# The lead of an attention and MoE kernel: other places for the first weight blocks and for the row scales

## The edit

Blocks 0 to 3 are cut in the odd steps of pairs 0 to 3, instead of blocks 0 to 5 in both steps of pairs 1 to 3. Blocks 4 and 5 are cut in the two steps of pair 4: ScalarE writes their high parts there, one in each step, and GpSimd both low parts at the end of the lead, behind the cut of v. In step (0, 1) ScalarE cuts the block after `cut_q` of the next head, and elsewhere where it did. SyncE loads block 6 in step (4, 0), and blocks 7 and 8 at the end of step (4, 1); before, these three were loaded in steps (3, 0), (3, 1) and (4, 0). On VectorE, the row scales of an even step come before the norm's sum and not after it, and the norm's gates (`phi_gates`) move from the odd step into the even one. Pair 0 keeps its order there.

```diff
@@ -312,8 +312,8 @@
             return 4 * n + 1 + ("E1", "E4", "O0", "O1").index(piece)
 
         def first_block(n, p):
-            k = 2 * n + p - 2
-            return k if 0 <= k < GV else None
+            k, even = divmod(2 * n + p - 1, 2)
+            return k if not even and 0 <= k < FIRST else None
 
         def qk_home(u):
             return qk_first if isinstance(u, int) and u % 2 and u < 2 * FIRST + 2 else qk_st
@@ -547,6 +547,9 @@
                 k = first_block(n, p - 1)
                 if k is not None:
                     stage_block(0, 0, k + NST)
+                if n == FIRST and p == 1:
+                    for k in (GV + 1, GV + 2):
+                        stage_block(0, 0, k)
 
             load_qk(0)
             sp.dma_start(beta_b[:, :], beta.partition_broadcast(P)).then_inc(ld_beta, DMA)
@@ -742,6 +745,8 @@
                         pool.memset(m_hl[j][:, :].bitcast(F32), 0.0).then_inc(m_zero, 1)
                 if n == FIRST and p == 1:
                     cut_v(n, 0)
+                    for k in (GV - 2, GV - 1):
+                        low_w(0, k)
 
             def step(n, p, old, turn, scoring, r, b, q, cut):
                 if turn:
@@ -1274,7 +1279,8 @@
                         high_w(0, k)
 
                 if p == 0:
-                    block()
+                    if n == FIRST:
+                        high_w(0, GV - 2)
                     cut_q(n, 1)
                     exp_tile(n, p, 0)
                     second_tail(n, p)
@@ -1295,9 +1301,12 @@
                         move_tile(n - 1, 1, QT - 1)
                     exp_tile(n, p, 0)
                     second_tail(n, p)
-                    block()
+                    if old:
+                        block()
                     exp_tile(n, p, 1)
                     cut_q(n + 1, 0)
+                    if not old:
+                        block()
                     odd_chunks(2 * n + 1, 0)
                     exp_tile(n, p, 2)
                     move_phi(n, 0)
@@ -1317,6 +1326,7 @@
                     cut_q(n + 1, 0)
                     odd_chunks(2 * n + 1, 0)
                     exp_tile(n, p, 2)
+                    high_w(0, GV - 1)
                     move_hi(n, p, "phi", 0, None)
                     move_hi(n, p, "head", 0, None)
                     move_hi(n, p, "phi", 1, None)
@@ -1684,15 +1694,17 @@
                     mask_tile(n, 1, 0)
                     if n == 0:
                         mask_tile(n, 1, 1)
-                    phi_norms(n)
                     if n >= 1:
                         row_scales(n, 1)
+                    phi_norms(n)
                     phi_inverses(n)
+                    if n >= 1:
+                        phi_gates(n)
                 elif n < FIRST:
                     if n >= 1:
                         mask_tile(n, p, 1)
-                    phi_gates(n)
                     if n == 0:
+                        phi_gates(n)
                         row_scales(n, p)
                     phi_scaled(n)
                     mask_tile(n, p, 2)
```

## What the kernel has to compute

```python
q, k, v: (4, 8, 576, 64)         # B, H, S, D; M_prev (4, 8, 64, 64), z_prev (4, 8, 64), beta (8)
a = softmax(causal(q @ k.T / 8)); a /= a.sum(-1) + 1e-9
local = a @ v
q_p = elu(q) + 1
mem_out = (q_p @ M_prev) / (q_p . z_prev + 1e-6)
attn = g * mem_out + (1 - g) * local            # g = sigmoid(beta), per head
x = attn as (2304, 512)
x = (sigmoid(x @ w_gate) * (x @ w_val)) @ w_out          # 512 -> 1536 -> 512
h = x @ w_in                                             # 512 -> 2048
out = (h * clip(h + 3, 0, 6) / 6) @ w_out2               # 2048 -> 512
```

## The kernel as it stood

| | before |
|---|---|
| measured, median of 3 (lowest, highest) | 1063.5 us (1062.13, 1063.52) |
| the profiled execution, and its span | 1061.97 us, 1060.2 us |
| PE busy in the span | 1039.2 us (98%) |
| DVE, ACT, POOL busy in the span | 710.3, 658.8, 541.1 us |
| from 50 to 80 us of the span: PE, DVE, ACT, POOL busy | 27.81, 27.24, 26.53, 28.31 us |
| from 90 to 130 us: PE, DVE, ACT, POOL busy | 39.72, 29.29, 31.87, 25.12 us |
| granted TensorE clock in all slices | 1.0 |

### Its profile

The page is one execution under the profiler, slowest core; times in us unless marked ns, Lnnn a source line. Parts: engine busy times, 40 slices in busy tenths (PEclk is TensorE's granted clock), DMA queues, the critical chain, the costliest instruction groups (busy, mean ns, idle before and its releaser), DMA issues.

```text
span 1060.2 us, 20632 instructions
## 1 busy us (share of the span) xinstructions
PE 1039.2 (98%) x6676; PEld 977.0 (92%) x6676; DVE 710.3 (67%) x1542; ACT 658.8 (62%) x1478; POOL 541.1 (51%) x594
## 2 busy tenths in 40 slices
PE   5999999999999999999999999999999999999998
PEld 4768999999999999999999999989888888889887
DVE  6986877877877877877746444765676656655553
ACT  5988777778777778877754433465556334543333
POOL 5997667568667668667536654168880101000000
PEclk9999999999999999999999999999999999999999
DMA  8553443442543442542224344444455444454411
GB/s 195 141 140 74 118 112 94 119 114 80 132 118 89 118 118 76 131 121 77 81 60 110 91 144 148 134 158 161 169 189 179 121 110 120 120 178 119 120 50 60
DMA packets 126350, 126.92 MB, mean 120 GB/s; under 512 B 12080, under 2 KB 92464, under 8 KB 126000
## 3 DMA queue, kind: packets, MB, share of 16 engines
q1 hardware_dynamic: 125968, 122.07, 41.4%
q10 hardware_dynamic: 288, 3.67, 0.9%
HBM read 106.30 MB, written 19.40 MB: 119 GB/s over the span
## 4 chain that ended last, share of the span: by engine, by line
PE 92%; ACT 3%; DVE 2%; issue 2%; POOL 1%; DMA 0%; SPq 0%; DVEq 0%; POOLq 0%; ACTq 0%
PE ps L835 87%; PE ps L879 4%; PE ps L892 1%; POOL prob L710 1%; ACT WG L1224 0%; DMA qk_st<-qk_t 0%; ACT h_gate L1387 0%; DVE Cb L1837 0%; ACT pt_hi L1196 0%; ACT L1241 0%; ACT L1387 0%; DVE h_val L1790 0%; DVE prob L1633 0%; ACT prob L1241 0%; DVE pt_lo L1573 0%
## 5 line engine op out<-in xcount | busy, mean ns | idle before, releaser
L835 PE MATMUL ps<-x_hi,WG 128*128 128x288 f32 x1536 | 322.0, 296 | 0.3 <-issue 0.2
L835 PEld LDWEIGHTS ps<-x_hi,WG 128*128 128x128 f32 x1536 | 250.6, 188 | 1.8 <-issue 1.0
L835 PE MATMUL ps<-x_lo,WG 128*128 128x288 f32 x768 | 226.2, 295 | 0.0
L835 PE MATMUL ps<-XC,WC 128*128 128x384 f32 x1008 | 202.1, 336 | 0.3 <-DVE Cb L1837 0.3
L835 PEld LDWEIGHTS ps<-XC,WC 128*128 128x128 f32 x1008 | 180.3, 188 | 15.2 <-issue 0.7
L673 POOL TENSOR_TENSOR WG<-stage,WG 128x512 fp32r<-128x512 f32 x96 | 124.7, 1317 | 91.2 <-ACT WG L1224 91.2
L835 PE MATMUL ps<-wo,G_hi 128*128 128x512 f32 x540 | 168.0, 392 | 0.0
L835 PE MATMUL ps<-h_hi,WO 128*128 128x288 f32 x768 | 164.8, 298 | 0.3 <-DVE Y L1810 0.2
L835 PEld LDWEIGHTS ps<-x_lo,WG 128*128 128x128 f32 x768 | 144.3, 188 | 0.5
L1837 DVE TENSOR_TENSOR Cb<-ps,Cb 128x384 f32<-128x384 f32 x168 | 89.1, 554 | 80.7 <-PE ps L835 79.2
L835 PEld LDWEIGHTS ps<-h_hi,WO 128*128 128x128 f32 x768 | 126.3, 188 | 1.5 <-DVE Y L1810 1.0
(11 more groups left out here) (143 smaller groups left out, 2053.6 us busy)
## 6 DMA issues: line engine op xcount, KB each, us to landing
WC<-w_in_parts SPq DMA_DIRECT2D x112, 256.0 KB, 2.7
stage<-w_out SPq DMA_DIRECT2D x64, 256.0 KB, 2.9
qk_st<-qk_t SPq DMA_DIRECT2D x54, 288.0 KB, 4.4
stage<-w_gate SPq DMA_DIRECT2D x48, 256.0 KB, 3.5
stage<-w_val SPq DMA_DIRECT2D x48, 256.0 KB, 2.9
w_in_parts<-WC SPq DMA_DIRECT2D x42, 256.0 KB, 2.0
qn_st<-q_n SPq DMA_DIRECT2D x16, 256.0 KB, 3.3
w_in_parts<-WC ACTq DMA_DIRECT2D x2, 1792.0 KB, 7.2
```

The lines of the kernel that those rows point to most:

```text
L835: return pe.matmul(o, l, r, start=start, stop=stop, skip_group_check=True)
```

## A guess before measuring

TensorE was taken to bound the kernel after 91 us and GpSimd to set the lead's period. Gains of 3 x 0.9 + 0.9 = 3.6 us, net 3.2 after costs, gave 1060.3 us, range 1058.4 to 1062.6.

## Timing with the edit

New time over old: 0.9982, so close to no change.

The changed kernel takes 1060.59 us, median of 17 runs (1058.92 to 1062.40), against 1062.48 us of the kernel before, median of 17 (1061.31 to 1063.52). The ratio is 0.9982 with a 95% interval of 0.9975 to 0.9989: 1.9 us less.

A forecast was written before the change was run, and what follows sets the result against it.

The forecast's parts named there:

- the scaling 0.9 us behind the last exp of the head before: In a pair of the lead, GpSimd scales rows at about 65.7 us and not at 66.90, 1.2 us earlier.
- GpSimd sets the period: In the lead, from 50.16 to 66.90 us, one pair, GpSimd idles about 1 us and so sets the period.
- the scales were late because they stood behind the norm's sum: Row scales ended at 66.70 us behind the norm's sum, which began at 64.97 after waiting 0.60 us for GpSimd's product.
- The sum: 0.9 us for each of pairs 1 to 3: Each of these pairs in the lead gets 0.9 us shorter, as VectorE's idle time limits what it keeps.
- the limit at VectorE's idle time: VectorE idles 1.35 us per pair; about 0.4 stays as a wait for the exp, so 0.9 us a pair.
- The sum: 0.9 us for the tail, from pair 4 to the first gate product: In pair 4, which had no block, the wait was 1.63 us, of which 0.9 is given back.
- The late landing of block 0: At the start, block 0 lands late and holds ScalarE over 1 us; with further delays 1064.5 us; slower had 0.06.
- The 0.4 us charged for the low part that is now made in step (0, 1): In step (0, 1) the low part of the block now cut there delays GpSimd by some 0.4 us net.
- The two low parts at the end of the lead: GpSimd idles 2.77 us before its next wait at the lead's end, which holds the two low parts of 1.26.
- only a shorter lead can move the end: After 91 us the kernel is TensorE's, 39.72 us busy between 90 and 130, so gains must come from the lead.

## Afterwards

### Why the prediction came out as it did

The prediction was 1060.3 us in a range of 1058.4 to 1062.6; the kernel took 1060.59 us. As a difference, 3.2 us less were forecast and 1.9 us were measured (1062.48 to 1060.59, ratio 0.9982, 0.9975 to 0.9989): the sign was right and for the most part the place, and the size was 1.7 times too large. The time came out closer than the difference, because the kernel before measured 1062.48 us over 17 runs and not the 1063.5 of the first three. A gain of over 0.2% had been given a chance of 0.70 and one within 0.2% only 0.24; 0.18% were measured, so the less likely of the two came, though the interval reaches to both sides of the bound.

**The main cause of the gain.** In an even step of the lead GpSimd multiplies phi by z, then made the low part of a weight block (1.27 us), and then, for the odd step, scales rows by numbers that VectorE makes in three small operations. Before, the scaling began 1.96 us after the product ended; after the change it begins 0.87 us after. GpSimd's cut of k for the next head stands behind the scaling, and TensorE's gap of 0.89 us ahead of that head's first scores is gone. The forecast had the scaling 0.9 us behind the last exp of the head before, and it is there (64.17 to 65.07 us). This took both halves of the change. With VectorE's new order alone it stayed 1.97 us after the product, the pair of heads grew from 16.75 to 17.03 us, and the kernel took 1061.98 us, a ratio of 0.9996 (0.9987 to 1.0005). With the blocks moved alone it was 1.63 us, the pair took 16.44 us and the kernel 1061.40 us, 0.9991 (0.9982 to 1.0000). The prediction had said that GpSimd sets the period; with the blocks moved alone GpSimd had 1.2 us less work in a pair (15.61 to 14.40) and the pair fell by 0.31 us only, so it is the waits through GpSimd that set it and not the amount of its work. With both parts the pair took 16.00 us. Over the lead from 33 us on, the traces give +0.16 us for the order, -0.53 for the blocks, and -1.71 for both together. The measured times alone can't tell this from a plain sum of two gains (0.4 and 1.0 us against 1.9), as each interval is some 1.5 to 2 us wide.

**Why they need each other.** The step of the prediction that said the scales were late because they stood behind the norm's sum named one of two causes. VectorE's first operation, an add on five numbers per row, takes 0.17 us alone, but when GpSimd's subtraction runs it ends with that subtraction: with the new order alone after 1.36 us beside a low part of 512 columns, and after 0.82 us in a run in which that low part was made in two halves of 256 columns, each time 0.03 or 0.04 us behind GpSimd's end. In that run the scaling began 1.42 us after the product and not 1.97. In the kernel before, the add at 65.71 took 0.50 us and ended at 66.21, and the low part at 66.17. The 0.73 us that GpSimd idled were the rest of VectorE's chain after GpSimd had itself let it go. So an earlier place in VectorE's order brings nothing to this wait while the low part stands there, and with the low part gone the norm's sum really is what stands ahead. The Trainium skill states on its page "SBUF — State Buffer", section "Who interferes with whom", that VectorE in a 2-port mode, which a `tensor_scalar` can enter, contends with GpSimd for a shared pair of ports, and "Whoever issues first gets the shared pair for the whole instruction". The traces agree that the later one waits to the end: with the new order alone the add of the other head began 0.26 us behind the start of GpSimd's low part of k (75.11 and 74.85 us) and ended 0.02 us behind its end. That the first to start wins is less clear for the add of 1.36 us: its start stands 0.06 us ahead of that of the low part of 1.27 us (65.11 and 65.17), while the product in front of the low part ran to 65.20.

**Why the order alone made the pair longer.** Early in each even step VectorE makes the scales of the other head. The new order brings that add from just ahead of GpSimd's low part of k (57.72 and 58.03 us) to just behind its start (58.05 and 57.78). Before, only the last of the three operations was held (1.24 us) and GpSimd then idled 0.24 us; with the new order the first is held (1.18 us) and GpSimd idles 0.73 us. The low part of k in the odd step also runs 1.81 us and not 1.41, beside VectorE's low part of q. The odd step's row scaling, 2.05 against 2.62 us, gives back 0.57: 0.49 + 0.40 - 0.57 = 0.32 us, and 0.28 were measured. The whole change has these longer waits and operations too (0.73 and 1.81 us), and its pair takes 16.00 us all the same.

**The sum: 0.9 us for each of pairs 1 to 3.** Measured 0.21, 0.75 and 0.70 us, 1.66 in place of 2.7. In pair 1 of the kernel before, TensorE's first scores of the next head ran on, and the gap of 0.9 us shows first in pair 2:

```profile
38.89 0.30 PE L835 MATMUL ps<-k_hi,q_s 128*128 128x128 f32 x1
...
56.17 0.30 PE L835 MATMUL ps<-k_hi,q_s 128*128 128x128 f32 x1 [0.90 <-issue]
```

That pair took 16.21 us before and had little to give. I read one pair in its steady state and took it three times. In pairs 2 and 3 the gain stops at 16.00 us. The forecast had put the limit at VectorE's idle time, about 0.9 us a pair; the size nearly fits, the reason not. With four fifths of VectorE's product of phi and the norm left out, 1.2 us of its work in a pair, the pair still took 15.99 us. With the product of q and the low part of k left out for four of five score tiles, 0.73 us of TensorE's busy time in a pair, it took 15.86.

**The sum: 0.9 us for the tail, from pair 4 to the first gate product.** Measured 0.05 us (8.47 to 8.42). GpSimd did start the row scaling sooner, after a wait of 0.93 us and not 1.63, and TensorE's wait for the cut of k fell from 1.61 to 0.56 us. A new wait of 0.68 us for VectorE's masked maxima took its place. The kernel before, then the changed one:

```profile
89.31 0.30 PE L835 MATMUL ps<-k_hi,q_s 128*128 128x128 f32 x1 [1.61 <-POOL k_lo L658]
```

```profile
86.94 0.30 PE L840 MATMUL ps<-k_hi,q_s 128*128 128x128 f32 x1 [0.56 <-POOL k_lo L661]
...
89.49 0.35 PE L840 MATMUL ps<-k_hi,q_s 128*128 128x256 f32 x1 [0.68 <-DVE nmax L1643]
```

With VectorE's new order alone the tail took 8.20 us and with the blocks moved alone 8.50, so the order shortens it by 0.27 us and the blocks that are now cut in it take most of that back. The high part of block 5 on ScalarE had no term in the sum and cost 0.21 us: with it moved into ScalarE's idle time, the tail took 8.21 us.

**The costs.** The late landing of block 0 was seen rightly as a risk, and it was covered (1.32 us of waiting inside an idle time of 1.77). The 0.4 us charged for the low part that is now made in step (0, 1) didn't show: from TensorE's products for the third score tile of the first head to the first products with v of step (1, 1) passed 23.46 us, and 23.53 before. The 0.33 us by which the lead's first mark lies later came in ahead of that. The two low parts at the end of the lead fit in GpSimd's idle time, as forecast: 1.45 us of it were left.

**Behind the lead.** The prediction said that only a shorter lead can move the end, as the kernel is TensorE's after it. The traces show 0.52 us gained behind the first gate product too, and it goes with VectorE's new order. From that product to VectorE's first copy of an output passed 30.63 us in the kernel before and 30.58 with the blocks moved alone, and 30.10 to 30.12 us in all six runs that have the new order, alone or with other changes. The order alone so loses 0.16 us in the lead and wins 0.52 behind it, which fits the 0.4 us that its time fell. Which wait gives the 0.52 us was not followed.

**What stays open.** What fixes the pair at 16.00 us: no engine is busy for more than 15.52 of it, and less work on VectorE or TensorE hardly moves it, so it may be a loop of waits through several engines, in which VectorE still waits 0.51 us for the last exp ahead of the row scales; no run shortened that exp.

### What to carry to other kernels

When an engine waits for small numbers from VectorE right behind its own long GpSimd operation, compare the ends: if VectorE's short operation ends with GpSimd's, the waiting engine has delayed its own input, and the long operation has to move before VectorE's order can help. Two changes to one wait can be worth more together than apart: by the traces one alone made the pair 0.28 us longer, the other alone 0.31 us shorter, and both together 0.75 us shorter. So a wait is followed to what holds its releaser, and not only to what stands ahead of it. A gain per round is counted from the first round that shows the wait, and at both ends of the loop the next wait behind it is looked for.

### What the runs showed of the hardware that was not expected

- An add on 128 x 5 numbers of fp32 took 0.17 us alone, and 1.36, 1.18 or 0.82 us while a GpSimd subtraction of 512, 576 or 256 columns ran; it ended 0.02 to 0.04 us after it.
- The reverse holds as well: GpSimd's low part of k took 1.81 us and not 1.41 where VectorE's low part of q, an operation with two inputs in SBUF, was running when it began (52.98 us; VectorE from 52.31 to 53.50). GpSimd's end less 1.41 us is 53.38, 0.12 us ahead of the end of VectorE's operation.
- At the start of the changed kernel a small VectorE operation (`gate_1mg`, 128 x 32) took 0.66 us where the kernel before shows 0.17. It began 0.05 us behind the start of GpSimd's high part of k (8.76 and 8.71 us), and 0.05 us ahead of it before (8.69 and 8.74). In the other six traces it took 0.17 or 0.18 us. So 0.1 us in the distance of two starts became the 0.4 us by which the first stretch differs between these two traces.
